# A fused attention and two mixers: chunk ends and starts moved to GpSimd, products on a cleared buffer ahead of the first pair, the first loads through two queues

**Trace summary.** How to read it: one execution, slowest core, us unless ns; L and a number is a source line. 1 busy time by engine, 2 the same in 40 slices (tenths; PEclk the granted TensorE clock), 3 DMA queues, 4 the chain that set the end, 5 groups by cost and what they waited for, 6 DMA issues and landing times.

```text
span 601.0 us, 11881 instructions
## 1 busy us (share of the span) xinstructions
PE 574.9 (96%) x4226; PEld 554.1 (92%) x4226; DVE 366.5 (61%) x614; ACT 290.1 (48%) x509; POOL 35.9 (6%) x66
## 2 busy tenths in 40 slices
PE   0898999999999999999999999999999999999997
PEld 0787888899999999999999999999999999999996
DVE  6899999777695557446754686556055705570250
ACT  5699999666553334424443536125222522262111
POOL 3223333100000000000000000000000000000000
PEclk9999999999999999999999999999999999999999
DMA  8988989477011230112023550200120010001102
GB/s 169 206 237 255 254 254 301 127 248 253 13 40 41 67 97 35 63 58 75 13 106 104 238 172 2 79 1 1 65 93 1 0 52 26 1 1 40 39 1 81
DMA packets 31113, 58.74 MB, mean 98 GB/s; under 512 B 3680, under 2 KB 23136, under 8 KB 30688
## 3 DMA queue, kind: packets, MB, share of 16 engines
q1 hardware_dynamic: 31072, 58.21, 31.7%
HBM read 44.04 MB, written 14.16 MB: 97 GB/s over the span
## 4 chain that ended last, share of the span: by engine, by line
PE 74%; DVE 3%; issue 2%; ACT 1%; DVEq 0%; ACTq 0%
PE gate_ps L1074 17%; PE theta_bank L1074 11%; PE ringc L1074 11%; PE small_ps L1074 10%; PE mix_ps L1540 8%; PE mix_ps L1545 8%; PE mix_ps L1541 8%; PE small_ps L1504 1%; PE mix_ps L1074 1%; DVE stats L2072 1%; DVE w_lo L79 0%; ACT v L1930 0%; DVE x L1738 0%; DVE vn L2090 0%; ACT w_hi L74 0%
## 5 line engine op out<-in xcount | busy, mean ns | idle before, releaser
L1540 PE MATMUL mix_ps<-w_hi,z_hi 128*128 128x384 f32 x288 | 98.7, 343 | 0.0
L1541 PE MATMUL mix_ps<-w_lo,z_hi 128*128 128x384 f32 x288 | 96.7, 336 | 0.0
L1545 PE MATMUL mix_ps<-w_hi,z_lo 128*128 128x384 f32 x288 | 73.6, 337 | 0.0
L1074 PE MATMUL gate_ps<-w_hi,w_lo 128*128 128x384 f32 x192 | 64.3, 335 | 0.0
L1074 PE MATMUL gate_ps<-w_hi 128*128 128x384 f32 x192 | 64.3, 335 | 0.0
L1074 PE MATMUL gate_ps<-w_lo,w_hi 128*128 128x384 f32 x192 | 64.2, 335 | 0.0
L74 ACT ACTIVATE g_hi<-gate 128x384 fp32r<-128x384 f32 x32 | 16.8, 526 | 81.6 <-DVE gate L2122 81.6
L2118 DVE TENSOR_TENSOR gate<-gate_ps,b_all 128x384 f32<-128x384 f32 x32 | 17.8, 557 | 62.5 <-PE gate_ps L1074 62.5
L1540 PEld LDWEIGHTS mix_ps<-w_hi,z_hi 128*128 128x128 f32 x288 | 54.2, 188 | 0.1
L1541 PEld LDWEIGHTS mix_ps<-w_lo,z_hi 128*128 128x128 f32 x288 | 54.3, 188 | 0.0
L1545 PEld LDWEIGHTS mix_ps<-w_hi,z_lo 128*128 128x128 f32 x288 | 51.9, 188 | 0.3 <-DVE z_lo L79 0.3
(11 more groups left out here) (161 smaller groups left out, 1402.2 us busy)
## 6 DMA issues: line engine op xcount, KB each, us to landing
f_raw<-in_fT_dram SPq DMA_DIRECT2D x32, 144.0 KB, 3.6
k_raw<-in_kT_dram SPq DMA_DIRECT2D x32, 144.0 KB, 3.2
q_raw<-in_qT_dram SPq DMA_DIRECT2D x32, 144.0 KB, 3.8
v_raw<-in_vC_dram SPq DMA_DIRECT2D x16, 288.0 KB, 4.3
xT<-y_sb SPq DMA_DIRECT2D x32, 144.0 KB, 3.5
xt<-xT SPq DMA_DIRECT2D x8, 576.0 KB, 4.1
w_raw<-in_wB_dram SPq DMA_DIRECT2D x6, 768.0 KB, 5.9
u<-xT SPq DMA_DIRECT2D x8, 576.0 KB, 5.0
```

The costliest lines, as they stand in the source:

```text
L1074: done = pe.matmul(out, a, b, start=(first and n == 0), stop=(last and n == len(terms) - 1))
L1540: pe.matmul(out, z, w_hi[:, weights_of[r]], start=(s == 0 and r == 0), stop=False)
L1541: pe.matmul(out, z, w_lo[:, weights_of[r]], start=False, stop=False)
L1545: last = pe.matmul(out, part(z_lo[i], r * DMODEL + d * 128, 128), w_hi[:, weights_of[r]], start=False, stop=(s == ST - 1 and r == 1))
```

**Old kernel.**

| what | value |
|---|---|
| median of 3 runs | 602.51 us (601.45 to 603.58) |
| the profiled execution | 602.97 us, its span 601.0 us |
| TensorE busy, whole span | 574.9 us (96%) |
| VectorE, ScalarE, GpSimd busy | 366.5 us, 290.1 us, 35.9 us |
| TensorE busy in 0 to 15 us and 15 to 32 us | 0.04 us, 15.47 us |
| DMA share and rate in 32 to 60 us, 60 to 100 us | 0.85, 248 GB/s; 0.93, 260 GB/s |
| chunk ends on ScalarE (L357) in 34 to 100 us | 12 of 633 ns |
| first column copy on VectorE (L545) in the same | 12 of 284 ns |
| mask on GpSimd (L320) in the same | 24 of 891 ns |

**Task.**

```python
# attention: q, k, v, f_logit are (4, 8, 768, 48)
f = 1.0 / (1.0 + np.exp(-f_logit))
for t in range(S):
    state = f[:, :, t, :, None] * state + np.einsum('bhd,bhe->bhde', k[:, :, t], v[:, :, t])
    y[:, :, t] = np.einsum('bhd,bhde->bhe', q[:, :, t], state)
x = y.transpose(0, 2, 1, 3).reshape(B, S, H * D)
# first mixer (_moe_ref): theta = x @ w_theta; token mixing of x*cos(theta) and x*sin(theta); a channel product
# second mixer (_moe2_ref): x @ w_in, norm over channels, token mixing, gate, @ w_out
```

**Change tried.**

- The copy of each chunk's first column (`chunk_starts`) and the chunk ends (`chunk_ends`) go to GpSimd. The ends are no longer an exponential of their own but a copy out of `w_dn`, which ScalarE has made already. GpSimd's masks wait until the keys of the next pair are scaled.
- VectorE scans pairs 0 and 1 in a row (`second_sums`) ahead of scaling pair 0.
- TensorE makes 11 products of 384 columns on a part of `w_raw` that VectorE sets to 1.0; nobody reads them.
- The second head's rows of f for pairs 0 and 1, and of k and q for pair 0, are loaded by ScalarE's queue. Part of the clearing moves from VectorE to GpSimd, and that of `kv_ps` behind the first pair's limit.

```diff
--- before.py
+++ after.py
@@ -24,6 +24,9 @@
 SUM_MAX, SUM_TOP, LOGIT_MIN = 38.0, 60.0, -40.0
 UNROLL = 4
+WARM_UPS, WARM_COLS = 11, 512
 HALF = SEQ // 2
@@ -191,10 +194,11 @@
         cleared = {name: sems.enter_context(nc.semaphore(f"{name}_cleared")) for name in "fqk"}
         rest_cleared = sems.enter_context(nc.semaphore("rest_cleared"))
-        Y_CLEARED, ENDS_CLEARED, KV_CLEARED = 2, 4, 5
+        Y_CLEARED, KV_CLEARED = 2, 3
         cap_set = sems.enter_context(nc.semaphore("cap_set"))
         ones_ready = sems.enter_context(nc.semaphore("ones_ready"))
         const_ready = mixer["const_ready"]
+        warm_ready = sems.enter_context(nc.semaphore("warm_ready"))
         def first(p):
             return p.reg is None and p.const == 0
@@ -232,22 +236,25 @@
                 c.open(sp)
             m["open"]()
-            def rows(raw, src, name, sem, p, b):
+            where_cleared = {("f", 0): (cleared["f"], 1), ("f", 1): (cleared["f"], 2), ("k", 0): (cleared["k"], 1),
+                             ("k", 1): (cleared["f"], 3), ("q", 0): (cleared["q"], 1), ("q", 1): (cleared["f"], 4)}
+            def rows(raw, src, name, sem, p, b, heads=(0, 1)):
                 if p.reg is None and p.const < 2:
-                    sp.wait_ge(cleared[name], b + 1)
-                for hd in range(2):
+                    sp.wait_ge(*where_cleared[name, b])
+                for hd in heads:
                     sp.dma_start(raw[b % 2][HEAD_AT[hd]:HEAD_AT[hd] + HDIM, :],
                                  src[p.times(1), hd * HDIM:(hd + 1) * HDIM, :]).then_inc(sem[b % 2].h, 16)
             def load_f(p, b):
                 sp.wait_ge(lg_done.h, lg_done.at(p.back(2), 1))
-                rows(f_raw, fT, "f", f_in, p, b)
+                rows(f_raw, fT, "f", f_in, p, b, (0,) if p.reg is None and p.const < 2 else (0, 1))
             def load_rest(p, b):
                 sp.wait_ge(k_done.h, k_done.at(p.back(2), 1))
-                rows(k_raw, kT, "k", k_in, p, b)
+                rows(k_raw, kT, "k", k_in, p, b, (0,) if first(p) else (0, 1))
                 sp.wait_ge(q_done.h, q_done.at(p.back(2), 1))
-                rows(q_raw, qT, "q", q_in, p, b)
+                rows(q_raw, qT, "q", q_in, p, b, (0,) if first(p) else (0, 1))
                 sp.wait_ge(y_ps.h, y_ps.at(p.back(4), 2))
                 sp.dma_start(v[b][:, :].rearrange("p (h x) -> p h x", h=2),
                              vC[p.times(1), :, :, :].rearrange("h p x -> p h x")).then_inc(v_in[b].h, 16)
@@ -282,17 +289,21 @@
         @block.gpsimd
         def _(pool):
-            for c in (a_sb, top_done):
+            for c in (a_sb, top_done, starts_done, ends_done):
                 c.open(pool)
             mixer["pool"](pool)
             for i in range(2):
                 pool.memset(f_raw[i][:, :], 10.0).then_inc(cleared["f"], 1)
+            pool.memset(k_raw[1][:, :], 0.0).then_inc(cleared["f"], 1)
+            pool.memset(q_raw[1][:, :], 0.0).then_inc(cleared["f"], 1)
             for i in range(2):
                 pool.memset(cap[i][:, :], SUM_TOP).then_inc(cap_set, 1)
             pool.memset(causal[:, :], 1.0).then_inc(ones_ready, 1)
             pool.memset(ident[:, :], 1.0).then_inc(ones_ready, 1)
             pool.memset(heads_first[:, :], 1.0).then_inc(ones_ready, 1)
-            pool.wait_ge(ones_ready, 3)
+            for i in range(2):
+                pool.memset(ends[i][:, :], 0.0).then_inc(ones_ready, 1)
+            pool.wait_ge(ones_ready, 5)
             for at, n, row in ((0, HDIM, 0), (HDIM, HDIM, HEAD_AT[1]), (PAIR, ROWS - PAIR, HDIM)):
                 cols = heads_first[:, at:at + n]
@@ -305,6 +316,27 @@
             pool.memset(half_pi[:, :], HALF_PI).then_inc(const_ready, 1)
             pool.memset(eps[:, :], EPS).then_inc(const_ready, 1)
+            def chunk_starts(p, b):
+                i = b % 2
+                pool.wait_ge(ln_done.h, ln_done.at(p, 1))
+                if first(p):
+                    pool.wait_ge(cap_set, 2)
+                pool.wait_ge(cs_done.h, cs_done.at(p.back(2), 1))
+                pool.sem_inc(waits_passed, 1)
+                pool.tensor_copy(view(cap[i], 0, [[CHUNK, NCHUNK]]), view(csum[i], 0, [[CHUNK, NCHUNK]]))\
+                    .then_inc(starts_done.h, 1)
+            def chunk_ends(p, b):
+                i = b % 2
+                if first(p):
+                    pool.wait_ge(k_done.h, k_done.at(p, 1))
+                pool.wait_ge(w_done.h, w_done.at(p, 1))
+                pool.wait_ge(st_sb.h, st_sb.at(p.back(2), 1))
+                pool.sem_inc(waits_passed, 1)
+                pool.tensor_copy(view(ends[i], 0, [[NCHUNK, HDIM], [1, NCHUNK - 1]]),
+                                 view(w_dn[i], CHUNK - 1, [[0, HDIM], [CHUNK, NCHUNK - 1]])).then_inc(ends_done.h, 1)
             def sum_tops(p, b):
                 pool.wait_ge(cs_done.h, cs_done.at(p, 1))
                 pool.sem_inc(waits_passed, 1)
@@ -312,6 +344,8 @@
                     .then_inc(top_done.h, 1)
             def mask_scores(p, b):
+                if not last_pair(p):
+                    pool.wait_ge(k_done.h, k_done.at(p.back(-1), 1))
                 for hd in range(2):
                     pool.wait_ge(a_out.h, a_out.at(p, hd + 1))
@@ -320,23 +354,30 @@
                     pool.affine_select(out=group, in_=group, compare_op=ALU.is_ge, fill=0.0, base=0,
                                        pattern=[[0, 3], [1, CHUNK]], channel_multiplier=-1).then_inc(a_sb.h, 1)
-            pipeline(pool, [(sum_tops, 2), (mask_scores, 3)])
+            pipeline(pool, [(chunk_ends, 3), (chunk_starts, 1), (sum_tops, 2), (mask_scores, 3)])
         @block.scalar
         def _(act):
             m = mixer["scalar"](act)
-            for c in (a_out, lg_done, ln_done, w_done, ends_done, kt_sb, y_sbd):
+            for c in (a_out, lg_done, ln_done, w_done, kt_sb, y_sbd):
                 c.open(act)
             m["open"]()
+            second = slice(HEAD_AT[1], HEAD_AT[1] + HDIM)
+            for i in range(2):
+                act.wait_ge(cleared["f"], i + 1)
+                act.dma_start(f_raw[i][second, :], fT[i, HDIM:, :]).then_inc(f_in[i].h, 16)
             act.preload_act_table_set("natural_log_exp_and_others")
+            act.wait_ge(cleared["k"], 1)
+            act.dma_start(k_raw[0][second, :], kT[0, HDIM:, :]).then_inc(k_in[0].h, 16)
+            act.wait_ge(cleared["q"], 1)
+            act.dma_start(q_raw[0][second, :], qT[0, HDIM:, :]).then_inc(q_in[0].h, 16)
             def neg_logs(p, b):
                 i = b % 2
                 act.wait_ge(f_kept.h, f_kept.at(p, 1))
                 act.wait_ge(w_done.h, w_done.at(p.back(2), 2))
-                act.wait_ge(ends_done.h, ends_done.at(p.back(2), 1))
                 act.wait_ge(top_done.h, top_done.at(p.back(2), 1))
                 act.activation(csum[i][:, :], f_raw[i][:, :], ACT.Exp, scale=-1.0).then_inc(lg_done.h, 1)
                 act.wait_ge(lg_done.h, lg_done.at(p, 1))
@@ -347,16 +388,8 @@
                 act.wait_ge(cs_done.h, cs_done.at(p, 1))
                 act.wait_ge(q_done.h, q_done.at(p.back(2), 1))
+                act.wait_ge(ends_done.h, ends_done.at(p.back(2), 1))
                 act.activation(w_dn[i][:, :], csum[i][:, :], ACT.Exp, scale=-1.0).then_inc(w_done.h, 1)
-            def chunk_ends(p, b):
-                if first(p):
-                    act.wait_ge(rest_cleared, ENDS_CLEARED)
-                act.wait_ge(st_sb.h, st_sb.at(p.back(2), 1))
-                act.activation(view(ends[b % 2], 0, [[NCHUNK, HDIM], [1, NCHUNK - 1]]),
-                               view(csum[b % 2], CHUNK - 1, [[0, HDIM], [CHUNK, NCHUNK - 1]]), ACT.Exp, scale=-1.0)\
-                   .then_inc(ends_done.h, 1)
             def growths(p, b):
                 i = b % 2
@@ -403,7 +436,7 @@
                     act.wait_ge(const_ready, 7)
                     m["first_z"]()
-            pipeline(act, [(neg_logs, 1), (keys_out, 3), (theta_hi, 2), (decays, 2), (growths, 2), (scores_copy, 3), (chunk_ends, 2),
+            pipeline(act, [(neg_logs, 1), (keys_out, 3), (theta_hi, 2), (decays, 2), (growths, 2), (scores_copy, 3),
                            (first_turns, 3), (first_z, 4), (y_out(0), 4), (y_out(1), 4), (first_x, 2)])
         @block.tensor
@@ -412,6 +445,11 @@
             for c in (a_ps, kt_ps, kv_ps, y_ps):
                 c.open(pe)
             m["open"]()
+            pe.wait_ge(warm_ready, 1)
+            for _ in range(WARM_UPS):
+                pe.matmul(kt_ps_[:, 0:WARM_COLS - 128], w_raw[:, 0:128], w_raw[:, 128:WARM_COLS], start=True, stop=True)
             pe.wait_ge(const_ready, 5)
             def values(b, hd, c):
@@ -515,17 +553,18 @@
         @block.vector
         def _(dve):
             m = mixer["vector"](dve)
-            for c in (f_kept, starts_done, cs_done, q_done, k_done, a_masked, st_sb):
+            for c in (f_kept, cs_done, q_done, k_done, a_masked, st_sb):
                 c.open(dve)
```

(31 more changed lines are left out.)

**Predicted.** VectorE was taken to set the pace in the attention's steady part, busy 39.70 of 40 us. The sum was 602.5 - 4.0 - 3.5 = 595.0, with 0.8 us back for loads: 595.8 us, range 591.5 to 601.0.

**Outcome.** Change in run time: -0.54%.

The changed kernel took 599.21 us (median of 15 runs, 595.98 to 602.51) beside 602.51 us before (15 runs, 600.85 to 604.03): ratio 0.9946, interval 0.9931 to 0.996, some 3.3 us less.

The account below looks back on a forecast made before the run.

Parts of the forecast that it names:

- 4.0 us less in the steady part: Attention's steady part: moving the first-column copy to GpSimd takes 0.33 us from VectorE for some 13 pairs, -4.0 us.
- 3.5 us less at the start: Start of the attention: earlier f, the second scan filling a hole and products against TensorE's slowness give -3.5 us together.
- 0.8 us back for loads: Loads: 0.8 us added to the forecast time, since the DMA share is 0.93 at 260 GB/s.
- should take most of: Start, TensorE: products on the cleared buffer remove most of the slowness, 1.3 us for pair 0, about as much for pair 1.
- The products took 9.23 us, as forecast: Start, TensorE: the products are some 9 to 12 us of work, ending before pair 0's keys are ready.
- the forecast 0.33 us a pair: Steady part: the first-column copy starts 0.33 us before its scan, so moving it saves VectorE that much a pair.
- the DMA share of 0.93 at 260 GB/s: Loads: DMA use in the profile before, the reason given for adding 0.8 us to the forecast.
- 1 forecast: Start: VectorE reaches pair 0's f 1 us earlier than 6.74 us, with less clearing and half the load on a second queue.
- The second scan was counted as filling a hole and leaving the path: Start, VectorE: it fills the 1.52 us wait for pair 2's f; its 1.76 us no longer stands between pairs 0 and 1.
- The mixers passed the shift on: After the attention: the mixers, bound by TensorE, pass the start's shift on nearly whole.
- GpSimd's added work did not slow VectorE: Slower case, chance 0.07: slow products hold back pair 0 by 3 us, GpSimd's copies and masks hold up every pair; 605 us.

**Why the prediction was wrong.**

The prediction was 595.8 us, 6.7 us less than before: 4.0 us less in the steady part, 3.5 us less at the start, 0.8 us back for loads. Measured were 599.2 us, 3.3 us less, so the direction was right and the size twice too large. Of the missing 3.4 us the start has some 2.2.

**Main cause: the start, forecast at 3.5 us, gave 1.35 us, because TensorE's clock fell again.** The step that failed is that the products, which end before pair 0's keys are ready, "should take most of" the slow first pairs away. The products took 9.23 us, as forecast, and ended at 11.63 us. Then TensorE was idle for 2.71 us ahead of pair 0 and for 2.20 us behind it. Pair 0 still went at full speed (scores 1.61 us instead of 2.93), but the granted clock fell to 0.50, and pair 1 paid: scores 2.93 us, output products 2.80 us, and 8.4 us from pair 1 to pair 2 where it had been 7.6. In a second profile of the same kernel the clock fell within pair 0's scores (2.12 us), behind the first gap alone, and pair 3 started at the same time. Three runs show that the gaps are the cause:

- the kernel before with the 11 products alone took 602.38 us, ratio 1.0004;
- the kernel before with 15, and 3 more in the gap behind pair 0, took 599.44 us, ratio 0.9948, as large a gain as the whole change;
- the changed kernel with the gaps filled in the same way took 597.69 us (ratio 0.9916), and its pair 3 started 4.0 us earlier than before the change; 3.5 was forecast.

The 15 executions of the changed kernel point the same way: the two fastest (595.98 and 596.14 us) had a mean granted clock of 0.997 and 0.998, the two slowest (601.21 and 602.51 us) of 0.988 and 0.987. The clock is not all of it, as one at 0.997 took 599.66 us.

The Trainium skill, "TensorE: Matmul & The Clock Gate", section "What's actually happening", says that the throttled state is the default and that activity releases it. The traces agree: in all five profiles of kernels with 11 products and the gaps left open the clock went to 0.50 at most 1.8 us behind the end of a gap of 2.0 to 3.1 us, and it stayed at 1.00 through the start in all that had them filled. The profile before already had both in it: slow products for 12 us and idle time between them. What the prediction did not ask is whether the new products left idle time too. No run filled one gap alone, so which of the two counts more stays open; in four of the five profiles the clock was down before the second.

**The steady part: the saving on VectorE is there, the term for loads was mostly too small: 0.6 to 2.6 us, not 0.8.** The forecast took 4.0 us out of VectorE and gave 0.8 back; of the measured 3.3 us some 2.0 lie behind the start. From pair 3 to pair 15 the kernel before took 69.22 us, the changed one 68.13 us in one profile and 66.21 us in a second: 1.1 and 3.0 us less, where 3.2 were forecast. Where f was not late the forecast 0.33 us a pair came out nearly whole. With values loaded for 16 of 128 partitions the period (the time from one pair to the next, pairs 3 to 13) was 5.49 us, against 5.79 in the kernel before with the same cut; with f issued ahead of values and stores it was 5.48 us, against 5.83 before. No run moved the first column's copy alone, so that all of this is the copy's is not shown. In the changed kernel itself the period was 5.75 and 5.56 us, as VectorE waited for f (1.9 and 0.4 us in 56 us). So the DMA share of 0.93 at 260 GB/s was the right warning, but its size depends on the execution: beside the 65.58 us that pairs 3 to 15 took with fewer bytes, 0.6 us in a good one and 2.6 us in a bad one. The kernel before with fewer bytes took 602.83 us, no less, so this wait is new with the change.

**The parts of the start.** VectorE took up f of pair 0 1.2 us earlier (1 forecast), but pair 0's turning started only 0.62 us earlier. Pair 0's scan started 0.83 us earlier, since it waited 0.46 us for the first column's copy, which is now GpSimd's and stood behind GpSimd's clearing and constants. And the scan of pair 1 now stands ahead of pair 0's scaling. The second scan was counted as filling a hole and leaving the path. It fills one of 1.5 us and opens another: VectorE then waits 1.73 us for pair 0's scores. With the gaps filled and f issued early the time was 595.24 us with the two scans in a row, 594.94 us with the second put back, and 594.27 us with two products fewer as well, so that they no longer held pair 0 up: there the two scans in a row are worth nothing. Without the products the changed kernel took 599.92 us, and its pair 3 started at 34.48 us, no earlier than before the change. Its gain (ratio 0.9957, 2.6 us) lies behind the start; in its profile it is 1.0 us from pair 3 to pair 15 and 0.6 us from there to the end.

**What came as forecast.** The mixers passed the shift on: 497.4 us from pair 15's turning to the end before, 497.8 and 497.6 us after. GpSimd's added work did not slow VectorE in the steady part, its masks waiting for the keys: the scan took 1741 ns against 1758 before, the keys' product 951 against 984 ns. Without that wait the scan took 1875 ns against 1736 in an otherwise equal variant, but the ratios (0.9896 and 0.9887) do not tell the two apart.

Filling TensorE's gaps and issuing f earlier together gave 595.24 us, ratio 0.9887 (0.987 to 0.9905), at a granted clock of 1.00 in all executions. This is about the forecast time, but with two things added that the change does not have.

**What to carry to other kernels.**

Products that only bring TensorE to full speed should reach to the first real one and through the gaps behind it until the stream is dense: here idle gaps of 2 to 3 us undid 9 us of them, and with the first gap filled one of 1.3 us did not. When an operation is taken off a full engine, look at the next limit and at the order in which its loads are issued; in one execution a load that was late by 1.8 us cost the clock as well. Before an operation is moved into a hole, look whether it stands in another hole already. When a small copy goes to another engine, look at what that engine still has to do when the first copy is wanted.

**What the runs showed of the hardware that was not expected.**

- **The record of the clock misses the first slow stretch.** In the kernel before the granted clock reads 1.00 in all windows of the start, from 23 to 25 us too, while the scores that run there (22.60 us) take 2.94 us, as they do at a recorded 0.50. With the 11 products ahead of pair 0 and nothing else changed, 21 to 25 us is recorded as 0.50 and the scores there take 2.94 us. Compare durations of one shape, not the record alone. Mean clocks can be compared only among kernels with the products for the same reason: without them the changed kernel has 0.998 to 1.00 and is slow at its start all the same. The Trainium skill, "TensorE: Matmul & The Clock Gate", section "Seeing it yourself", warns that the clock's events in a profile are unreliable; this case agrees. The rows of the kernel before:

```profile
22.60 2.94 PE L443 MATMUL att_ps<-qs,ks 48*128 48x128 f32 x24
```

```profile
23.00:25.00 2.00, 2.00 (x22) 2.00 (x22) 1.57 (x3) 1.37 (x3) 0.19 (x1) 1.00 1.01 203
```

- **Where the clock falls varies.** In two profiles of the changed kernel it fell between 19 and 20 us and between 15 and 16 us; in the one with f issued earlier it was down when pair 0 came at 14.34 us, behind the gap ahead of it. In the one with filled gaps and late f it fell between 43 and 44 us. Once down, it stayed so for some 7 to 14 us, though TensorE was busy for most of them.
- **GpSimd's copy beside a VectorE scan** took 2069 ns for 112x240 elements where it took 618 ns elsewhere, and the scan 1875 instead of 1736 ns.
- What sets how late f lands in one execution and not in another stays open; no run here tells. In the bad case the DMA moved 254 GB/s at a share of 1.05 from 60 to 90 us, in the good one 277 GB/s at 1.01, so each byte took more of the DMA's time.
